# Last stage of an attention and two-MoE kernel: g handed over in parts at both ends, next rows turned inside a product, results signalled singly, last wait on SyncE

## The edit

The last stage is changed in these places. In the first group the first unit's g is made in parts of 128x512 and taken in parts. The turning of the next group's rows moves from before a second product to its middle, between row blocks 1 and 2. In the last group's last two units six of the eight casts to the high half go from VectorE to ScalarE, and VectorE's operations are ordered so that another part's multiplication stands between those that depend on each other. The last product signals each of the four result banks by itself, and ScalarE copies each when it is signalled. The last group's results are put outside GpSimd's loop, and SyncE awaits the last stores in GpSimd's place.

```diff
...
     SAFE_DECAY = 0.8
     UF = 4
     NQ = F2T // UF
+    BY_DVE = UF // 2
 
     whole = ExitStack()
     with whole:
...
         ids_ready = unit_sem("ids_ready")
         res_ready = [unit_sem(f"res_ready{s}") for s in range(GT // P)]
         res_stored = sem("res_stored")
+        res_done = sem("res_done")
         res_free = unit_sem("res_free")
         h2_done = [unit_sem(f"h2_done{f}") for f in range(UF)]
         h2_ready = [unit_sem(f"h2_ready{f}") for f in range(UF)]
...
         def group(g):
             return g + 1 + U_LEAD
 
+        def unit_g(g, q):
+            in_lead = isinstance(g, int) and g * NQ + q < 0
+            return unit(g, q) + (0 if in_lead else UF - 1)
+
         def part(g, q):
-            return unit(NG - 1, NQ - 2) + (q - (NQ - 2)) * UF
+            if g == 0:
+                return unit(0, q)
+            return unit_g(NG - 1, NQ - 2) + (q - (NQ - 2)) * UF
 
         def unsafe(eng):
             eng.wait_ge(safe_known, 1)
...
                 sp.sem_inc(sp_go, 1)
                 with sp.Fori(1, NG) as g:
                     load_rows(g)
+                sp.wait_ge(res_stored, NG * STORES)
 
             @block.gpsimd
             def _(pool):
...
                             in_=res[:, s, :], in_offset=None,
                             bounds_check=NT * P - 1, oob_is_err=False).then_inc(res_stored, 16)
 
-                with pool.Fori(0, NG) as g:
+                with pool.Fori(0, NG - 1) as g:
                     put_results(g)
                     pool.wait_ge(res_stored, g * STORES + STORES)
                     pool.sem_inc(res_free, 1)
+                put_results(NG - 1)
 
             @block.scalar
             def _(act):
...
                     for s in range(GT // P):
                         nc.scalar.activation(res[:, s, :], ps_res[s][:, 0:DM], ACT.Copy).then_inc(res_ready[s], 1)
 
+                def cast_parts(g, q, f0):
+                    for f in range(f0, UF):
+                        act.wait_ge(g_ready, part(g, q) + f)
+                        nc.scalar.activation(g_hi[:, q % 2, f], n2[:, q % 2, f], ACT.Copy).then_inc(g_high, 1)
+
+                def last_results(g):
+                    act.wait_ge(res_free, group(g - 1))
+                    for s in range(GT // P):
+                        act.wait_ge(res_done, s + 1)
+                        nc.scalar.activation(res[:, s, :], ps_res[s][:, 0:DM], ACT.Copy).then_inc(res_ready[s], 1)
+
                 def one_unit(g, q, at_start, at_end):
-                    act.wait_ge(g_ready, unit(g, q - 2))
+                    act.wait_ge(g_ready, unit_g(g, q - 2))
                     for f in range(UF):
                         act.wait_ge(h2_done[f], unit(g, q))
                         nc.scalar.activation(h2[:, q % 2, f, :], ps_h2[f][:], ACT.Copy).then_inc(h2_ready[f], 1)
...
                 for q in range(NQ):
                     one_unit(NG - 1, q, False, True)
                 inverse(NG - 1, NQ - 1)
-                results(NG - 1)
+                cast_parts(NG - 1, NQ - 2, BY_DVE)
+                cast_parts(NG - 1, NQ - 1, 0)
+                last_results(NG - 1)
 
             @block.vector
             def _(dve):
...
                     p = q % 2
                     dve.wait_ge(inv_done, unit(g, q))
                     nc.vector.tensor_tensor(n2[:, p], n2[:, p], e2[:, p], ALU.mult).then_inc(tanh_ready, 1)
-                    dve.wait_ge(tanh_ready, unit(g, q))
+                    dve.wait_ge(tanh_ready, unit_g(g, q))
                     nc.vector.tensor_tensor(n2[:, p], n2[:, p], h2[:, p], ALU.mult).then_inc(g_ready, 1)
-                    dve.wait_ge(g_ready, unit(g, q))
+                    dve.wait_ge(g_ready, unit_g(g, q))
                     dve.wait_ge(g_used, unit(g, q - 2))
                     nc.vector.tensor_copy(g_hi[:, p], n2[:, p]).then_inc(g_high, 1)
-                    dve.wait_ge(g_high, unit(g, q))
+                    dve.wait_ge(g_high, unit_g(g, q))
                     nc.vector.tensor_tensor(g_lo[:, p], n2[:, p], g_hi[:, p].bitcast(F32), ALU.subtract).then_inc(g_split, 1)
 
-                def finish_parts(g, q):
-                    p, at = q % 2, part(g, q)
+                def times_inverse(g, q, f):
+                    p = q % 2
+                    nc.vector.tensor_tensor(n2[:, p, f], n2[:, p, f], e2[:, p, f], ALU.mult).then_inc(tanh_ready, 1)
+
+                def times_h(g, q, f):
+                    p = q % 2
+                    dve.wait_ge(tanh_ready, part(g, q) + f)
+                    nc.vector.tensor_tensor(n2[:, p, f], n2[:, p, f], h2[:, p, f], ALU.mult).then_inc(g_ready, 1)
+
+                def high_part(g, q, f):
+                    p = q % 2
+                    dve.wait_ge(g_ready, part(g, q) + f)
+                    nc.vector.tensor_copy(g_hi[:, p, f], n2[:, p, f]).then_inc(g_high, 1)
+
+                def low_part(g, q, f):
+                    p = q % 2
+                    dve.wait_ge(g_high, part(g, q) + f)
+                    nc.vector.tensor_tensor(g_lo[:, p, f], n2[:, p, f], g_hi[:, p, f].bitcast(F32), ALU.subtract).then_inc(g_split, 1)
+
+                def parts_begin(g, q):
                     dve.wait_ge(inv_done, unit(g, q))
                     dve.wait_ge(g_used, unit(g, q - 2))
+
+                def finish_parts(g, q):
+                    parts_begin(g, q)
                     for f in range(UF):
-                        nc.vector.tensor_tensor(n2[:, p, f], n2[:, p, f], e2[:, p, f], ALU.mult).then_inc(tanh_ready, 1)
-                        dve.wait_ge(tanh_ready, at + f)
-                        nc.vector.tensor_tensor(n2[:, p, f], n2[:, p, f], h2[:, p, f], ALU.mult).then_inc(g_ready, 1)
-                        dve.wait_ge(g_ready, at + f)
-                        nc.vector.tensor_copy(g_hi[:, p, f], n2[:, p, f]).then_inc(g_high, 1)
-                        dve.wait_ge(g_high, at + f)
-                        nc.vector.tensor_tensor(g_lo[:, p, f], n2[:, p, f], g_hi[:, p, f].bitcast(F32),
-                                                ALU.subtract).then_inc(g_split, 1)
+                        times_inverse(g, q, f)
+                        times_h(g, q, f)
+                        high_part(g, q, f)
+                        low_part(g, q, f)
+
+                def last_parts(g):
+                    parts_begin(g, NQ - 2)
+                    for f in range(BY_DVE):
+                        times_inverse(g, NQ - 2, f)
+                        times_h(g, NQ - 2, f)
+                        high_part(g, NQ - 2, f)
+                        low_part(g, NQ - 2, f)
+                    for f in range(BY_DVE, UF):
+                        times_inverse(g, NQ - 2, f)
+                        if f > BY_DVE:
+                            low_part(g, NQ - 2, f - 1)
+                        times_h(g, NQ - 2, f)
+                    parts_begin(g, NQ - 1)
+                    for f in range(UF):
+                        times_inverse(g, NQ - 1, f)
+                        if f > 0:
+                            low_part(g, NQ - 1, f - 1)
+                        else:
+                            low_part(g, NQ - 2, UF - 1)
+                        times_h(g, NQ - 1, f)
+                    low_part(g, NQ - 1, UF - 1)
 
                 def one_unit(g, q, at_start, at_end):
                     p = q % 2
...
                         dve.wait_ge(h2_ready[f], unit(g, q))
                     nc.vector.tensor_scalar(e2[:, p], h2[:, p], CAP, None, ALU.min).then_inc(capped, 1)
                     if at_start and q == 1:
-                        finish(g, 0)
+                        finish_parts(g, 0)
                     dve.wait_ge(exp_done, unit(g, q))
                     nc.vector.scalar_tensor_tensor(n2[:, p], e2[:, p], 2.0, e2[:, p], ALU.add, ALU.mult).then_inc(n_ready, 1)
                     if q == NQ - 1:
...
                             rows_low(g + 1)
                             next_ids(g + 1)
                     if at_end and q == NQ - 1:
-                        finish_parts(g, q - 1)
+                        last_parts(g)
                     elif not (at_start and q <= 1):
                         finish(g, q - 1) if q else finish(g - 1, NQ - 1)
 
...
                         one_unit(g, q, False, False)
                 for q in range(NQ):
                     one_unit(NG - 1, q, False, True)
-                finish_parts(NG - 1, NQ - 1)
 
             @block.tensor
             def _(pe):
...
                                                   start=False, stop=(j == KT - 1))
                         mm.then_inc(h2_done[f], 1)
 
-                def second(g, q):
-                    pe.wait_ge(g_split, unit(g, q))
-                    for s in range(GT // P):
+                def second(g, q, parts=range(GT // P)):
+                    pe.wait_ge(g_split, unit_g(g, q))
+                    for s in parts:
                         if q == 0:
```

(16 more changed lines are left out.)

## The program it belongs to

```python
def _moe2_ref(x, w_in, w_out):            # x (3072, 384), w_in (384, 2048), w_out (2048, 384), all float32
    h = x @ w_in
    sp = np.where(h > 20.0, h, np.log1p(np.exp(np.minimum(h, 20.0))))
    g = h * np.tanh(sp)
    return (g @ w_out).astype(np.float32)

def reference(...):
    x = attention(r, k, v, w, u)          # then to rows of 384
    x = _moe_ref(x=x, ...)
    return _moe2_ref(x=x, ...)
```

## Where the time went without the edit

| | |
|---|---|
| median of 3 runs | 759.01 us (758.14 to 760.44) |
| the profiled execution's own time | 759.47 us |
| its span | 757.7 us |
| busy: TensorE matmul, VectorE, ScalarE, GpSimd | 92%, 69%, 63%, 26% |
| mean granted TensorE clock | 0.971 |

### Its profile

How to read it: one execution, slowest core, us unless ns; L and a number is a source line. 1 busy time by engine, 2 the same in 40 slices (tenths; PEclk the granted TensorE clock), 3 DMA queues, 4 the chain that set the end, 5 groups by cost and what they waited for, 6 DMA issues and landing times.

```text
span 757.7 us, 11942 instructions
## 1 busy us (share of the span) xinstructions
PE 697.6 (92%) x4424; PEld 649.1 (86%) x4424; DVE 522.1 (69%) x597; ACT 474.7 (63%) x770; POOL 196.9 (26%) x173
## 2 busy tenths in 40 slices
PE   4999999927999999897999999999999999999992
PEld 4999989817999999886899989989998999899982
DVE  6789888656666666726777777667677777766691
ACT  2878787914666556436866666666676666657640
POOL 6466677640233323600000300210030003003002
PEclk9999999967999999998999999999999999999997
DMA  8978978223877775210010110001010101000001
GB/s 284 317 253 281 336 273 280 99 68 124 287 271 276 247 258 209 71 48 0 1 43 1 42 42 0 10 31 42 0 42 0 42 0 42 0 1 32 11 0 42
DMA packets 36814, 83.41 MB, mean 110 GB/s; under 512 B 4074, under 2 KB 19580, under 8 KB 36770
## 3 DMA queue, kind: packets, MB, share of 16 engines
q1 hardware_dynamic: 31728, 70.85, 27.6%
q0 software_dynamic: 4096, 11.77, 4.1%
q10 hardware_dynamic: 946, 0.21, 0.1%
HBM read 67.89 MB, written 15.79 MB: 110 GB/s over the span
## 4 chain that ended last, share of the span: by engine, by line
PE 75%; DVE 7%; issue 7%; POOL 4%; ACT 3%; DMA 2%; SPq 0%; POOLq 0%; DVEq 0%; ACTq 0%
PE ps_h L1699 8%; PE ps_h L1701 8%; PE ps_h L1700 8%; PE ps_out L1717 4%; PE ps_out L1716 4%; PE ps_out L1715 4%; PE ps_out L1653 3%; PE ps_out L1655 3%; PE ps_out L1654 3%; PE ps_h L1638 3%; PE ps_h L1640 3%; PE ps_h L1639 3%; PE ps_y L1095 3%; PE ps_x L1715 2%; PE ps_x L1716 2%
## 5 line engine op out<-in xcount | busy, mean ns | idle before, releaser
L1366 POOL DMA_INDIRECT out_rows<-res,ids x24 | 41.0, 1707 | 382.4 <-ACT res L1442 376.9
L1448 ACT ACTIVATE h<-ps_h 128x512 f32<-128x512 f32 x96 | 56.6, 599 | 123.7 <-PE ps_h L1701 90.7
L1699 PE MATMUL ps_h<-x_hi,both_hi 128*128 128x512 f32 x288 | 112.6, 391 | 0.8 <-ACT h L1448 0.8
L1701 PE MATMUL ps_h<-x_hi,both_lo 128*128 128x512 f32 x288 | 112.3, 390 | 0.0
L1700 PE MATMUL ps_h<-x_lo,both_hi 128*128 128x512 f32 x288 | 112.0, 389 | 0.0
L1591 DVE SCALAR_TENSOR_TENSOR n<-e 128x2048 f32<-128x2048 f32 x24 | 55.0, 2292 | 45.6 <-ACT e L1452 45.6
L1587 DVE TENSOR_SCALAR e<-h 128x2048 f32<-128x2048 f32 x24 | 29.5, 1227 | 75.1 <-ACT h L1448 75.1
L1701 PEld LDWEIGHTS ps_h<-x_hi,both_lo 128*128 128x128 f32 x288 | 54.0, 188 | 11.8
L1699 PEld LDWEIGHTS ps_h<-x_hi,both_hi 128*128 128x128 f32 x288 | 54.1, 188 | 11.6 <-issue 1.2
L1700 PEld LDWEIGHTS ps_h<-x_lo,both_hi 128*128 128x128 f32 x288 | 54.1, 188 | 10.6
L1717 PE MATMUL ps_out<-both_hi,g_lo 128*128 128x384 f32 x176 | 59.2, 336 | 0.0
(11 more groups left out here) (211 smaller groups left out, 1863.9 us busy)
## 6 DMA issues: line engine op xcount, KB each, us to landing
turned_in<-in_turned_rk SPq DMA_DIRECT2D x24, 512.0 KB, 5.7
w_raw<-in_moe_w SPq DMA_DIRECT2D x8, 1536.0 KB, 9.1
w_in<-in_moe_w SPq DMA_DIRECT2D x8, 1536.0 KB, 6.6
rk_in<-in_rows_rk SPq DMA_DIRECT2D x24, 384.0 KB, 4.8
v_in<-in_rows_v SPq DMA_DIRECT2D x24, 256.0 KB, 5.9
both_raw<-in_w_pieces SPq DMA_DIRECT2D x8, 768.0 KB, 4.8
x<-sorted_rows SPq DMA_DIRECT2D x6, 772.0 KB, 4.4
sorted_rows<-y_tok SPq DMA_DIRECT2D x8, 386.0 KB, 8.2
```

Source lines behind the costliest of these rows:

```text
L1448: nc.scalar.activation(h2[:, q % 2, f, :], ps_h2[f][:], ACT.Copy).then_inc(h2_ready[f], 1)
L1699: nc.tensor.matmul(ps_h2[f][:], win_hi[:, j, cols], x2_hi[:, j, :], start=(j == 0), stop=False)
L1701: mm = nc.tensor.matmul(ps_h2[f][:], win_lo[:, j, cols], x2_hi[:, j, :], start=False, stop=(j == KT - 1))
```

## Expected

In the last stage TensorE sets the time from about 384 us to the tail, VectorE at both ends. Sum: 759.0 + 4.5 (start) - 3.1 (middle) - 2.3 - 1.5 (tail) - 1.0 (last wait) = 755.6 us, range 753.0 to 758.2.

## On the chip

Change in run time: -0.48%.

The changed kernel takes 754.9 us (median; 753.0 to 757.99) against 759.42 us for the kernel before in the same comparison (756.5 to 760.44): ratio 0.9952, 95% interval 0.9929 to 0.9975, so 3.6 us faster by the ratio. (The means of the six runs each are 3.7 us apart, the medians 4.5.) The prediction was 755.6 us.

The account below looks back on a forecast made before the run.

Parts of the forecast that it names:

- The start: First group of the last stage: parts make VectorE's next work 1.9 us later; a loss of 4.5 us, 2.2 of it lateness.
- The clock at the start: TensorE idles before the second unit's product and gets the low clock again: 2.3 us of loss; without it 753.3 us.
- The middle: Later groups of the last stage: four turnings of rows no longer wait, 4 x 0.78, a gain of 3.1 us.
- The fear that the later turning makes the next h product wait for its rows: Slower case: 1.5 us more in four groups and the start's loss unrecovered give 762 us; chance of slower 0.05.
- The tail: End of the last stage: products end earlier with casts on ScalarE, gain 2.3 us; results copied and stored earlier, gain 1.5.
- The first term: Tail: with casts on ScalarE six parts take VectorE about 2.05 us, near TensorE's 2.07; products end 2.3 us earlier.
- The end of the span: Behind the last store: moving the last wait to SyncE gains 1 us of the 7.4 us there.

## Afterwards

### Why the prediction was right, and where its terms were off

The main cause of the measured outcome, 759.42 to 754.9 us or 3.6 us by the ratio, is that three gains outweigh one loss: later groups that no longer wait at the turning of rows (3.8 us), a shorter tail (3.5 us) and a shorter end behind the last store (1.8 us), against 4.9 us lost at the start of the stage, 4.5 of them by making and taking the first unit's g in parts. That the loss is real is shown by the kernel with the first unit whole again and all else changed: 751.97 us, ratio 0.9898 (0.9866 to 0.993), against 0.9952 for the whole change, and in its trace the first two groups take 4.5 us less. Put alone into the kernel before, the parts make it slower, 763.06 us, ratio 1.0037.

**The start.** The prediction said that the parts let the first product begin early and that this is lost, with more, since VectorE needs longer for four parts than for the whole and the second unit's g comes later. It did: 10.07 us for the parts (348.83 to 358.90), and the second unit's product starts 42.9 us after the stage's first cap instead of 41.0 with the first unit whole. TensorE idles 5.10 us ahead of it, where 5 to 7 were predicted. The first product's wait in the kernel before, 4.40 us long and followed by the lower clock, looked like the largest thing to be had in the stage. It was hidden: behind it TensorE again needed what VectorE's chain delivers, at a time that the first product does not set. A part costs more than a quarter of the whole because each operation has a share that does not shrink: 0.69 us for 128x512 and 2.29 for 128x2048 leave about 0.16 us at any size, and the cast, 0.43 and 1.23 us, the same. The Trainium skill, "VectorE: DVE Perf Modes", "The TRN2 errata", says that operations on SBUF operands run slower than specified by a fixed cost per instruction, not by a constant factor. These rows agree as to a fixed share: it is about 0.16 us at both sizes.

**The clock at the start.** The prediction put 2.3 us on the clock falling once more in the new wait. The clock as the reason for the slow first product of the kernel before holds in its trace: 0.50 were granted from 354.5 to 358.7 us. In the changed kernel the first half of the second unit's product took 6.83 us behind the 5.10 us wait, with a granted clock of 0.50 over its first 4.2 us, and 4.27 us at 1.00 with the first unit whole: 2.6 us. With 24 extra matmuls that filled 2.8 us of the wait, it started at the same distance from the cap and took 5.56 us; the kernel's time, 756.07 us, could not be told from the changed kernel's. The two levels are 1.2 and 2.4 GHz; the Trainium skill, "TensorE: Matmul & The Clock Gate", "Part 1: The HAM clock gate", has the same two states, the lower one the default that activity releases, and the granted 0.50 and 1.00 agree with the two levels. The start's loss of 4.5 us was measured as 4.9: 1.9 of lateness, 2.6 of clock, and 0.4 that stays with the first unit whole. The last is read from the traces: with the turning ahead of the product TensorE was at work again 40.59 us after the cap, with the product first it waits for the second g until 40.95.

**The middle.** Predicted was 0.78 us for each of four groups, 3.1 us; measured 0.95 (68.39 to 67.44 us from group to group), 3.8 us. The step that failed is the size of a wait: the idle time of 0.78 us in the row is counted from the recorded end of the last matmul, and a record of 0.39 us overlaps the next start, 0.23 us on, by 0.16. The stall is 0.78 + 0.16 us. With the rows turned ahead of the product again and all else changed, groups were 68.39 us apart and the kernel took 757.14 us. The fear that the later turning makes the next h product wait for its rows did not come true: no such wait is in the trace.

**The tail.** Predicted were 2.3 us from the casts on ScalarE and 1.5 from results signalled one by one; measured 2.0 and 1.5, separated by a kernel with the casts and the old order back on VectorE (last store 32.94 us after the last h copy, against 34.45 before and 30.95 changed). With the casts on ScalarE TensorE sets the pace: 2.08 us for a part without a gap, where it took 2.52 with a wait for VectorE before every part. The first term was too large by 0.3 us, and 0.2 of that is at the first part cast by ScalarE: TensorE starts it 2.72 us behind the part ahead instead of 2.52, since its low half waits for ScalarE's cast, so that only the steps behind it are short. VectorE's wait of 0.70 us ahead of the very last low half costs nothing: that half is ready at 743.02 us, and TensorE comes to it at 743.61.

**The end of the span.** This was the term most off. Predicted 1.0 us, measured 1.8: the time from the last store's end to the end of the span fell from 7.36 to 5.55 us, and with GpSimd's loop and wait put back it was 7.37. No row of the kernel before sized it, so that the 1.0 was a guess.

The forecast loss and gains sum to -3.4 us, those measured to -4.2; the terms for the end of the span and the middle were 0.8 and 0.7 us short, that for the start 0.4 us too kind, that for the tail 0.3 us too large. The errors partly cancel: that 3.4 lies so near the 3.6 us of the ratio is in part luck.

### What to carry to other kernels

Before splitting an operation so that its consumer can start earlier, follow the producer's own chain past it: where the producer sets the time again one step later, the split only adds its fixed cost per piece, here 1.9 us in exchange for a 4.4 us wait that was already hidden. At the very end, where nothing comes behind it, both kernels have the split, and no run here shows the tail without it; there, sharing the pieces' operations between VectorE and ScalarE gave 2.0 us, and no more, since TensorE's own 2.08 us for a piece then set the pace. A bundle that is faster as a whole is worth taking apart: here one of its parts cost 4.5 us, more than the net gain of 3.6.

### What was not expected of the hardware

In these traces the granted clock fell after shorter idle times than the wait of 4.4 us in the kernel before suggested. In the changed kernel TensorE idled for 2.45 us ahead of the fourth h product, and the clock fell right behind it (columns: busy us and instructions of TensorE's matmuls, its weight loads, VectorE, ScalarE and GpSimd, then the granted clock):

```profile
361.40:363.80 2.40, 0.00 (x0) 0.00 (x0) 0.00 (x0) 2.40 (x3) 0.00 (x0) 1.00 0.00 0
363.80:367.90 4.10, 4.05 (x11) 3.27 (x12) 1.23 (x1) 3.99 (x5) 0.00 (x0) 0.58 0.01 4
```

It fell there when the matmuls ran again, while in the 5.10 us wait it had fallen before they did. A wait of 2.48 us, left by the 24 extra matmuls, was followed by 0.50 as well. Idle times of 0.78 and 1.58 us left it at 1.00 in these traces. Of the 7.36 us between the last store and the end of the span, 1.8 hung on which engine awaits the stores and how its last iteration is written, though the stores land 2.6 us after their issue in both kernels. And the stages ahead of the change, with the same code, reached the last stage at times 5.5 us apart in eight profiles, more than the whole effect, so that spans of single profiles could not be compared without a common starting point.
